# One transpose moved between units of an attention pair, and one order of VectorE's list changed in the expert loop

## What was changed

Unit 3 copies three of tile 4's four transposed pieces in place of four; the fourth is transposed and copied in unit 5, as a part of its own ahead of tile 6's three. The wait for unit 5's copy stands before the product that needs that piece, and the exponential that overwrites tile 4 waits for unit 5's transposes. In VectorE's list for an expert tile, the half split of the last weights stands behind both low parts of the hidden rows.

```diff
-UNITS = [((0, 0, 4),), ((0, 4, 1), (1, 0, 1), (2, 0, 1)), ((3, 0, 4),), ((4, 0, 4),), ((5, 0, 3),), ((6, 0, 3),), ((7, 0, 2), (8, 0, 2))]
+UNITS = [((0, 0, 4),), ((0, 4, 1), (1, 0, 1), (2, 0, 1)), ((3, 0, 4),), ((4, 0, 3),), ((5, 0, 3),), ((4, 3, 1), (6, 0, 3)), ((7, 0, 2), (8, 0, 2))]
...
-            h, i = TILES[UNITS[u][0][0]]
-            n = i + 1
-            dst = PT[:, h, P * i:P * i + n * PSTEP].rearrange("p (c s) -> p c s", s=PSTEP)[:, :, 0:P]
-            return [(dst, turned(0, n).rearrange("p (c q) -> p c q", c=n))]
+            parts, col = [], 0
+            for k, c0, n in UNITS[u]:
+                h, i = TILES[k]
+                first = P * i + c0 * PSTEP
+                dst = PT[:, h, first:first + n * PSTEP].rearrange("p (c s) -> p c s", s=PSTEP)[:, :, 0:P]
+                parts.append((dst, turned(col, n).rearrange("p (c q) -> p c q", c=n)))
+                col += n
+            return parts
...
                 for k in GROUPS[g]:
                     act.wait_ge(max_done, NBLK * n + BANK_END[k])
+                    if k == 4 and not (isinstance(n, int) and n == 0):
+
+                        act.wait_ge(t_done, NU * n - NU + 6)
...
                 hidden_lo(i, 0)
+                hidden_lo(i, 1)
                 with dve.If(half):
                     dve.wait_ge(ex_hi, 4 * i + 4)
                     dve.tensor_tensor(wL[3][:, 0:2].rearrange("p c n -> p (c n)"), raw_set(3, half)[:, 0:UC // 2],
                                       f32(wH[3][:, 0:2]).rearrange("p c n -> p (c n)"), ALU.subtract).then_inc(ex_lo3_first, 1)
                 with dve.Else():
                     dve.sem_inc(ex_lo3_first, 1)
-                hidden_lo(i, 1)
                 x_lo(i + 1, psT[:, 0, :])
...
                     first, end = (O_SPLIT, NBLK) if bank else (0, O_SPLIT)
+                    if (bank, c) == (1, 3):
+
+                        pe.wait_ge(pt_act, NU_ACT * n + NU_ACT)
                     if (bank, c) == (0, 0):
 
                         pe.wait_ge(pt_dve, NU_DVE * n + NU_DVE)
-                        pe.wait_ge(pt_act, NU_ACT * n + NU_ACT)
```

## What the kernel has to compute

```python
scores = scale * np.matmul(q, k.transpose(0, 1, 3, 2))          # q, k, v: (4, 8, 576, 64)
scores = np.where(block_i >= block_j, scores, -1000000000.0)    # blocks of 64
attn = np.exp(scores - np.max(scores, axis=-1, keepdims=True))
attn = attn / (np.sum(attn, axis=-1, keepdims=True) + 1e-09)
attn_out = np.matmul(attn, v)
...
h = np.maximum(np.maximum(x @ w1, x @ w2), x @ w3)              # x: (2304, 512), w: (512, 768)
x = h @ w_out
...
do_compute = x @ w_skip > 0                                     # the other rows stay as they are
e_idx = np.argmax(x @ w_gate, axis=1)
for e in range(E):                                              # of rows in xc = x[do_compute]
    h = np.maximum(xc[mask] @ w1[e], 0.0)                       # mask = (e_idx == e)
    y[mask] = gate_w[mask, None] * (h @ w2[e])
out[do_compute] = xc + y
```

## The kernel as it stood

| what | value |
|---|---|
| time, median of 3 runs | 586.55 us (585.45 to 587.07) |
| profiled execution: its time, its span | 586.89 us, 584.8 us |
| PE, DVE, ACT, POOL busy | 567.0, 408.6, 246.4, 234.1 us |
| from 50 to 80 us (attention): PE, DVE, ACT, POOL busy of 30.00 us | 29.52, 23.83, 20.52, 22.10 us |
| granted TensorE clock, whole span | 0.996 of full speed |
| scores of the third group (L1392, 128x384) of two pairs in a row begin at | 59.46, 69.73 us |
| the ReLU of the expert tiles' first half on VectorE (L1231) begins at | 528.14, 541.09, 554.02, 566.96 us |

### Its profile

How to read it: one execution, slowest core, us unless ns; L and a number is a source line. 1 busy time by engine, 2 the same in 40 slices (tenths; PEclk the granted TensorE clock), 3 DMA queues, 4 the chain that set the end, 5 groups by cost and what they waited for, 6 DMA issues and landing times.

```text
span 584.8 us, 12127 instructions
## 1 busy us (share of the span) xinstructions
PE 567.0 (97%) x3545; PEld 480.7 (82%) x3545; DVE 408.6 (70%) x1115; ACT 246.4 (42%) x626; POOL 234.1 (40%) x278
## 2 busy tenths in 40 slices
PE   8999999999999999999999999999999998999994
PEld 6667676766779999998998999899899976777772
DVE  5887878878761123784787388388549887499993
ACT  4676767667661121122122122122211451578671
POOL 4778677776852110130222022023113332244444
PEclk9999999999999999999999999999999999999998
DMA  6334435354305001002001100200101630799910
GB/s 172 103 121 127 136 106 145 99 137 125 108 28 174 1 37 72 2 1 109 2 1 39 69 0 0 108 0 0 72 37 31 258 127 5 275 415 416 401 57 19
DMA packets 32620, 60.39 MB, mean 103 GB/s; under 512 B 13821, under 2 KB 20093, under 8 KB 29392
## 3 DMA queue, kind: packets, MB, share of 16 engines
q1 hardware_dynamic: 30320, 57.51, 28.7%
q0 software_dynamic: 1856, 2.44, 1.3%
q10 hardware_dynamic: 416, 0.10, 0.1%
HBM read 50.36 MB, written 11.45 MB: 106 GB/s over the span
## 4 chain that ended last, share of the span: by engine, by line
PE 77%; ACT 7%; DVE 5%; issue 5%; DMA 2%; SPq 1%; DVEq 1%; POOL 1%; ACTq 1%; POOLq 0%
PE psS L1542 39%; PE psO L1425 8%; PE psT L1587 8%; PE psT L1446 7%; ACT prob L800 4%; PE psS L1587 4%; PE psS L1392 4%; PE psS L1379 3%; DMA raw<-wexp 2%; DVE wL L1216 2%; ACT wH L911 2%; PE psS L1613 1%; PE psS L1382 1%; PE psT L1613 1%; PE psO L1467 1%
## 5 line engine op out<-in xcount | busy, mean ns | idle before, releaser
L1542 PE MATMUL psS<-xsH,WH 128*128 128x384 f32 x432 | 145.9, 338 | 0.0
L1542 PE MATMUL psS<-xsH,WL 128*128 128x384 f32 x432 | 144.5, 335 | 0.0
L1542 PE MATMUL psS<-xsL,WH 128*128 128x384 f32 x432 | 144.5, 334 | 0.0
L665 POOL TENSOR_TENSOR hL<-hmax,hH 128x384 fp32r<-128x384 f32 x36 | 43.3, 1203 | 201.4 <-ACT hH L877 201.4
L1095 DVE SCALAR_TENSOR_TENSOR dot_junk<-xo,w9b 128x512 bf16<-128x512 f32 x135 | 98.5, 785 | 0.0
L598 POOL TENSOR_SCALAR prob<-prob,rinv 128x576 f32<-128x576 f32 (+2 forms) x144 | 82.2, 590 | 30.9 <-DVE rinv L1019 30.9
L1024 DVE TENSOR_REDUCE nmax<-psS 128x1 f32<-128x576 f32 (+2 forms) x144 | 66.3, 506 | 23.4 <-PE psS L1382 18.2
L1542 PEld LDWEIGHTS psS<-xsH,WH 128*128 128x128 f32 x432 | 81.1, 188 | 0.7 <-DVE xsL L1042 0.3
L1542 PEld LDWEIGHTS psS<-xsL,WH 128*128 128x128 f32 x432 | 81.1, 188 | 0.2
L1542 PEld LDWEIGHTS psS<-xsH,WL 128*128 128x128 f32 x432 | 81.1, 188 | 0.0
L800 ACT ACTIVATE prob<-psS,nmax 128x576 f32<-128x576 f32 (+2 forms) x144 | 76.8, 549 | 7.5 <-DVE nmax L1024 7.5
(11 more groups left out here) (202 smaller groups left out, 901.9 us busy)
## 6 DMA issues: line engine op xcount, KB each, us to landing
raw<-wexp SPq DMA_DIRECT2D x24, 1024.0 KB, 10.3
wst<-wpack SPq DMA_DIRECT2D x16, 384.0 KB, 3.2
kraw<-kT SPq DMA_DIRECT2D x16, 288.0 KB, 3.2
out<-xo SPq DMA_DIRECT2D x18, 256.0 KB, 2.1
x_rows<-xo SPq DMA_DIRECT2D x18, 256.0 KB, 2.3
vd<-v_main SPq DMA_DIRECT2D x16, 256.0 KB, 3.0
qd<-qT SPq DMA_DIRECT2D x16, 192.0 KB, 2.6
w9b<-w SPq DMA_DIRECT2D x1, 2304.0 KB, 8.8
```

Source lines behind the costliest of these rows:

```text
L665: pool.tensor_tensor(hL[:, j, :], hmax[j % 2][:], f32(hH[:, j, :]), ALU.subtract).then_inc(h_lo, 1)
L1542: last = pe.matmul(psS[:, m, 0:TB], w_up(wb, m, kc, j), xb[:, kc, :], start=(kc == 0 and r == 0), stop=(kc == DC - 1 and r == 2))
```

## Measured

The kernel now needs 0.56% less time.

The kernel after takes 583.05 us (median of 5 runs, 582.55 to 583.32) against 586.40 us (median of 5 runs) of the kernel before: 3.35 us less, a ratio of 0.9944 with a 95% interval of 0.9929 to 0.9958. The profiled execution took 582.94 us and its span is 580.8 us (before: 586.89 and 584.8).

What follows compares the result with a forecast made beforehand. The prediction took TensorE as the bound in both stages. From 586.55 us it subtracted 1.6 us for attention and 1.2 us for the expert loop, giving 583.8 us, range 582.2 to 585.8.

Steps and rivals of the forecast that it cites:

- 1.6 us forecast: Attention: third group's scores and last unit's transposes come about 0.1 us sooner; 0.11 us per pair, 1.6 us over 15 pairs.
- one superfluous step: Attention: ScalarE's unit 3 copy, about 0.08 us shorter after transposes ending 0.11 us sooner, brings the exponentials 0.19 us sooner.
- The other half of the argument: Attention: last unit's transposes move by about the same, since maxima before VectorE's copy wait for score matmuls coming 0.11 us sooner.
- the blocked instruction: Expert loop: VectorE's half split takes 3.37 us, running only after GpSimd's split; the second hidden low part stands behind it.
- 1.2 us forecast: Expert loop: about 0.4 us gained per tile over three tiles, 1.2 us in sum.
- about 0.4 us goes from each tile: Expert loop: with the second hidden low part put first, TensorE's recorded 0.40 us wait goes from each of three tiles.
- the other two tiles give little: Expert loop: the first tile is bound by transfers and the last by GpSimd's stores, so only three tiles were counted.
- The feared loss: Attention: unit 5's longer copy delays exponentials, normalisation and next transposes 0.2 us in each of 15 pairs; 588.3 us, slower 0.05.

## Review

### Why the prediction was right

The forecast was 583.8 us with 582.2 to 585.8, 2.8 us less than before, and 583.05 us was measured, 3.35 us less. The gain has two parts of about equal size, and each stage has the same period with its change alone as with both. In attention TensorE's transpose moved from a stretch that TensorE alone fills into one whose length VectorE sets (0.11 to 0.12 us per pair). In the expert loop a VectorE instruction no longer stands behind one that GpSimd blocks (0.52 us per tile).

**Attention: right in size (1.6 us forecast), with one superfluous step.** With the transpose moved and the expert loop left as it was, the kernel took 584.84 us against 586.41: 1.57 us less by the medians, 1.1 (0.6 to 1.6) by the ratio of runs taken together, and 1.72 us less in the attention stage of the profile. The main cause is where TensorE's work lies. Ahead of the second group's scores no wait of TensorE's matmuls is recorded, and a piece taken out there shortens every pair by one transpose, 0.11 to 0.12 us. Between those scores and the last unit's transposes it waited 0.16 us; there the piece fits in free, because VectorE's maxima and copy fix the length of that stretch at 3.0 us, counted from the second group's scores, with six pieces (3.00) or with seven (2.99). 15 pairs of 0.115 us make 1.7 us.

The forecast began with ScalarE: its copy of unit 3 is 0.49 us in place of 0.60, so the exponentials and the third group's scores come sooner. That happens, and it alone brings nothing. With only the copy shortened (one transposed piece left uncopied), and the transposes as before, those scores came 0.10 us sooner and the pair still took 10.27 us. With the transpose moved and ScalarE made as slow as before by copying in three instructions, the pair took 10.17 to 10.18 us, against 10.15 to 10.16 with one. The other half of the argument, that VectorE's maxima wait for score matmuls that now come one transpose sooner, was the one that counted; both halves gave about 0.11 us, so the size came out right either way.

**Expert loop: right about the blocked instruction, wrong about the engine that sets the pace, and one term too small (1.2 us forecast, 1.69 measured by the medians, 1.6 by the ratio).** With the list order alone changed the kernel took 584.72 us against 586.41. VectorE's half split makes no headway while GpSimd's runs: it took 3.34 to 3.37 us where it began 0.1 us after GpSimd's, 1.67 to 1.70 where it began 1.8 us after it, and 1.22 where GpSimd was made to wait for it; in the first two cases it ended 1.07 to 1.09 us after GpSimd's end. Whatever stands behind it in VectorE's list waits too. That this, and not the list order as such, was the cost is shown by the kernel that keeps the old order and lets GpSimd start after VectorE's half: two of its three tile periods are 12.42 and 12.43 us, as with the new order (the third, 12.84, has a wait for gathered rows).

The Trainium skill, "SBUF — State Buffer", section "Who interferes with whom", states that a VectorE instruction with two SBUF inputs and a GpSimd instruction that reads SBUF exclude each other for the whole instruction. By that rule a half split that comes second must end about one undisturbed run after GpSimd's. The trace agrees nearly: it ends 1.07 to 1.09 us after it, and an undisturbed one takes 1.22 us.

The step that was mis-sized is "about 0.4 us goes from each tile", taken from the wait recorded at TensorE's matmul. The period fell by 0.52 us per tile (12.93 to 12.95, then 12.42). Two tiles of the kernel before, from TensorE's timeline:

```profile
533.99 1.17 PE L1613 MATMUL psT<-wH,hidH 128*128 128x512 f32 x4
535.56 1.19 PE L1613 MATMUL psT<-wH,hidL 128*128 128x512 f32 x4 [0.40 <-DVE hidL L1226]
536.59 1.08 PE L1613 MATMUL psT<-wL,hidH 128*128 128x512 f32 x4
...
547.10 1.17 PE L1613 MATMUL psT<-wH,hidH 128*128 128x512 f32 x4
548.49 1.20 PE L1613 MATMUL psT<-wH,hidL 128*128 128x512 f32 x4 [0.23 <-DVE hidL L1226]
549.53 1.08 PE L1613 MATMUL psT<-wL,hidH 128*128 128x512 f32 x4
```

In the tile that was read, the matmuls on hidL began 1.57 us after the group before them, and 1.00 us after it in the new kernel; in the next two it was 1.39 us. The group after the stalled one came 1.03 to 1.04 us later in place of 0.92. The recorded wait (0.40, then 0.23 us) is less than the lost spacing.

The wait was also read on the wrong engine. The forecast took TensorE for the bound in both stages. In attention that holds, but in the expert tiles of the kernel before VectorE was busy 40.00 of 40.00 us (526 to 566 us), the blocked time included, and TensorE 39.14. So the period of 12.94 us was the length of VectorE's list, and TensorE's wait followed from it. In the new kernel TensorE is busy 39.00 of 39.00 us and no wait of its matmuls is recorded. The kernel in which GpSimd goes second comes to the same 12.42 us, although VectorE there waits 1.55 us in the tile that was read; so 12.42 us is taken to be TensorE's own work. What a tile could gain was the difference of these two periods, 0.52 us, and not the wait. The three periods give 1.56 us, and the end 0.17 more. The forecast was right that the other two tiles give little. The first interval with a half split is 13.82 us with the new order alone and 13.85 us in the kernel before; ScalarE waits 1.54 and 0.57 us for the weights' transfers there. It was 12.87 us in the kernel with both changes, but also 12.96 with the transpose alone and the old order, so it isn't the order that sets it. At the last tile VectorE's result came 0.68 us sooner, counted from the tile's ReLU, but GpSimd's store only 0.17 us; its row shows 2.20 us of idle time ahead of it put down to no engine, so what held it isn't shown.

**The feared loss did not come.** The strongest way to the other side was that unit 5's longer copy delays the exponentials behind it, and all that follows, by 0.2 us per pair. The second instruction in unit 5 makes ScalarE's copy 0.65 us in place of 0.52, and the next exponentials begin 0.06 us later, counted from the second group's scores. Further on, the exponentials waited 0.16 us for VectorE's maxima before, and this slack takes up the delay: the last sums are read 5.96 us after those scores, against 5.95 before. GpSimd's multiplications (5.88 against 5.87) and the next transposes (7.11 in both) aren't later. The 588.3 us put on that loss fits a pair 0.2 us longer than before, with only the expert loop's gain left (586.55 + 3.0 - 1.2); with both gains kept and 3.0 us lost it would have been 586.8.

### What to carry to other kernels

Don't remove a short wait of the bounding engine by speeding up who releases it before you know what holds the next thing: here the wait went away with the copy alone and the period stayed. Look instead for a stretch of a fixed length in which the engine waits, and move work of its own into it from a stretch where it doesn't. And when an instruction is much longer than its size explains (3.34 us, and 1.22 us undisturbed), ask what it runs beside, and put behind it only what isn't awaited.

To size a removed wait in a loop, compare starts of one line across the stall with starts where there is none; the wait in brackets gave 0.23 to 0.40 us where 0.52 us were to be had. And take the busy times of the loop's own stretch first: over the whole span TensorE was busy 567.0 us and VectorE 408.6, yet in the expert tiles it was VectorE that had no idle time.

### What the runs showed of the hardware that was not expected

- While GpSimd's subtraction of two SBUF tensors ran (529.11 to 531.50), VectorE's subtraction with one operand in PSUM (hidL) took 0.69 us, as it does elsewhere, and the one with two SBUF operands, begun at 530.90, ended at 532.58. The blocked time is recorded as busy: with the same instructions VectorE is busy 7.7 us less over the span, and the five half splits alone are 8.15 us shorter (16.17 to 8.02). A full VectorE can be a blocked one.
- Cutting a ScalarE copy from PSUM into several costs little here: one of 128x384 took 0.49 us, the same as 128x128 and 128x256 took 0.55, and as three of 128x128 0.62.
- The first pair's third group of scores began anywhere from 9.43 to 10.12 us in seven profiled executions, ahead of all that the kernels differ in; spans of single executions differ by that much, so the stages were compared by their periods.
